# The low part of the bucket projection in PSUM rows of its own, joined on ScalarE and VectorE

### What is the reference?

```python
q_bits = (np.einsum('bhsd,dk->bhsk', q, proj) > 0)      # k_bits likewise; proj is (64, 6)
mask = q_bucket[:, :, :, None] == k_bucket[:, :, None, :]
scores = np.where(mask, scale * q @ k.T, -1e9)
attn = exp(scores - max) / (sum + 1e-9)
x = (attn @ v), heads side by side                       # (1536, 512)
h = x @ w_in;  x = (h * tanh(softplus(h))) @ w_out       # first layer, 512 -> 2048 -> 512
h = x @ w_in2; out = (P(h) / Q(h)) @ w_out2              # second layer, a ratio of polynomials
```

### What was edited?

The weights of the projection become 128 columns that hold the high part in the first 64 and the low part in the other 64. The high part of q (or k) times these weights gives high x high in PSUM rows 0 to 63 and high x low in rows 64 to 127; the low part of q (or k) is multiplied with the high columns, and zeros beside them. ScalarE copies rows 64 to 127 with the sign turned into `bit_low`, and VectorE compares rows 0 to 63 with it. `code` has 64 rows in place of 128. GpSimd's scaling, which had one operand for each row, now has two: it subtracts the constant as well.

```diff
-SETUP = 7
+SETUP = 11
...
+        bit_low = y_f[0:D, KT - 1, 0:HALF]
...
-        code = sb("code", [P, S], F32R, att)
+        code = sb("code", [D, S], F32, att)
...
-                    at = D * s + 32 * n
+                    at = 16 * s + 32 * n
...
-                for m, (w, y) in enumerate(((0, hi), (0, lo), (1, hi))):
-                    x = mm(bank[:, 0:HALF], pjm[:, 2 * n + w, :], y[:, half_cols[half]],
-                           start=n == 0 and m == 0, stop=n == 1 and m == 2)
+                for m, y in enumerate((hi, lo)):
+                    x = mm(bank[:, 0:HALF], pjm[:, 2 * n + m, :], y[:, half_cols[half]],
+                           start=n == 0 and m == 0, stop=n == 1 and m == 1)
...
+            def bits_part(i, half, bank=ps_r):
+                act.wait_ge(bit_mm, 2 * i + half + 1)
+                fn(bit_low, bank[D:P, 0:HALF], ACT.Copy, scale=-1.0).then_inc(bit_part, 1)
+
...
+                bits_part(0, 0)
+                act.wait_ge(r_ok, 1)
+                bits_part(0, 1, ps_t[:, 0, :])
                 exp(0, 0, 0)
                 exp(0, 0, 1)
...
+                    if s == 0 and t in (3, 5) and not (isinstance(i, int) and i == PAIRS - 1):
+                        bits_part(i + 1, t // 5)
...
-                nc.vector.tensor_scalar(code[:, half_cols[half]], bank[:, 0:HALF], 0.0, tab[:, P:P + 1],
-                                        ALU.is_gt, ALU.subtract).then_inc(r_ok, 1)
+                dve.wait_ge(bit_part, 2 * i + half + 1)
+                stt(code[:, half_cols[half]], bank[0:D, 0:HALF], 0.0, bit_low,
+                    ALU.add, ALU.is_gt).then_inc(r_ok, 1)
...
                 for n, sign in enumerate((-1.0, 1.0)):
-                    nc.vector.tensor_scalar(pjm[:, 2 * n, :], pj[:, n, :], sign, None, ALU.mult).then_inc(c_dve, 1)
-                dve.wait_ge(c_dve, 5)
+                    nc.vector.tensor_scalar(pjm[:, 2 * n, 0:D], pj[:, n, 0:D], sign, None, ALU.mult).then_inc(c_dve, 1)
+                    nc.vector.tensor_scalar(pjm[:, 2 * n + 1, 0:D], pj[:, n, 0:D], sign, None,
+                                            ALU.mult).then_inc(c_dve, 1)
+                    nc.vector.memset(pjm[:, 2 * n + 1, D:P].bitcast(F32), 0.0).then_inc(c_dve, 1)
+                dve.wait_ge(c_dve, 9)
                 for n, sign in enumerate((-1.0, 1.0)):
-                    stt(pjm[:, 2 * n + 1, :], pj[:, n, :], sign, pjm[:, 2 * n, :].bitcast(F32),
+                    stt(pjm[:, 2 * n, D:P], pj[:, n, D:P], sign, pjm[:, 2 * n, 0:D].bitcast(F32),
                         ALU.mult, ALU.subtract).then_inc(c_dve, 1)
...
-                ts(code[:], code[:].bitcast(F32), tab[:, P + 1:P + 2], 1.0, ALU.mult, ALU.mult).then_inc(code_ok, 1)
+                ts(code[:], code[:], tab[0:D, P:P + 1], tab[0:D, P + 1:P + 2], ALU.subtract, ALU.mult).then_inc(code_ok, 1)
```

More of the change, by code:

```diff
@@ L56 @@
 XL = 2
-SETUP = 7
+SETUP = 11
 DIST = 128
 def constant_table():
-    t = np.zeros((P, P + 2), np.float32)
+    t = np.zeros((P, P + 3), np.float32)
     t[:, :P] = np.eye(P)
+    t[:, P + 1] = 1.0
     for s in range(2):
[L67 to L70, removed]
+        t[16 * s + NBITS:16 * s + ROWS, P] = 1.0
+        t[32 + 16 * s:32 + 16 * s + NBITS, P] = 1.0
+        t[32 + 16 * s:48 + 16 * s, P + 1] = -BIG
+    t[:, P + 2] = -t[:, P] * t[:, P + 1]
     return t
@@ L112, in build @@
         o_part = sb("o_part", [P, 2, HALF], F32, att)
-        code = sb("code", [P, S], F32R, att)
-        tab = sb("tab", [P, P + 2], F32, att)
+        code = sb("code", [D, S], F32, att)
+        tab = sb("tab", [P, P + 3], F32, att)
         pjm = sb("pjm", [P, 4, P], F32R, att)
@@ L163, in build @@
         bit_mm = sem("bit_mm")
+        bit_part = sem("bit_part")
         code_ok, z_ok = sem("code_ok"), sem("z_ok")
@@ L338, in spread_code @@
                 for n, dst in enumerate((qa, ka)):
-                    at = D * s + 32 * n
+                    at = 16 * s + 32 * n
                     sp.dma_start(dst[D:D + ROWS, s, :].bitcast(F32),
-                                 code[at:at + ROWS, :].bitcast(F32)).then_inc(spread[s], 16)
+                                 code[at:at + ROWS, :]).then_inc(spread[s], 16)
             def next_pair(i):
@@ L1100 @@
             for r in range(2):
-                at = 64 * s + 32 * n + NBITS * r
+                at = 16 * s + 32 * n + NBITS * r
                 pj[s, :, n, at:at + NBITS] = inputs["proj"]
+                pj[s, :, n, D + at:D + at + NBITS] = inputs["proj"]
     laid["proj"] = pj.reshape(P, 2 * P)
```

### Where does the old version spend its time?

The page is one execution under the profiler, slowest core; times in us unless marked ns, Lnnn a source line. Parts: engine busy times, 40 slices in busy tenths (PEclk is TensorE's granted clock), DMA queues, the critical chain, the costliest instruction groups (busy, mean ns, idle before and its releaser), DMA issues.

```text
span 791.8 us, 12539 instructions
## 1 busy us (share of the span) xinstructions
PE 764.4 (97%) x3792; PEld 650.8 (82%) x3792; DVE 674.2 (85%) x747; ACT 585.2 (74%) x1073; POOL 579.1 (73%) x475
## 2 busy tenths in 40 slices
PE   4899999999999899999999999999999999999998
PEld 3799999999988788888888888888888888888886
DVE  3788888888886899988888789979999898859984
ACT  2688889888896677757655667779888787668774
POOL 2557676686653799978876699978987687747864
PEclk8999999999999999999999999999999999999999
DMA  7647547557340033100000012221200100010001
GB/s 201 152 99 185 153 105 180 141 119 183 83 118 1 16 91 107 53 1 2 1 0 1 1 46 61 62 74 36 71 26 1 54 1 0 1 42 13 1 1 53
DMA packets 35757, 50.19 MB, mean 63 GB/s; under 512 B 3840, under 2 KB 20480, under 8 KB 35712
## 3 DMA queue, kind: packets, MB, share of 16 engines
q1 hardware_dynamic: 35712, 49.63, 24.2%
HBM read 26.42 MB, written 3.15 MB: 37 GB/s over the span
## 4 chain that ended last, share of the span: by engine, by line
PE 91%; issue 2%; DVE 2%; ACT 1%; SPq 1%; DMA 1%; POOL 1%; DVEq 0%; ACTq 0%; POOLq 0%
PE bank L549 11%; PE bank L550 11%; PE bank L548 11%; PE ps_o L483 9%; PE ps_t L463 6%; PE ps_s L448 6%; PE bank L575 6%; PE bank L576 6%; PE bank L577 6%; PE bank L583 6%; PE bank L585 6%; PE bank L584 6%; PE ps_r L424 2%; DVE x_f L834 1%; SPq L329 1%
## 5 line engine op out<-in xcount | busy, mean ns | idle before, releaser
L1057 POOL TENSOR_TENSOR g_lo<-t_g,g_hi 128x512 fp32r<-128x512 f32 x96 | 125.2, 1304 | 68.6 <-ACT g_hi L733 68.6
L904 DVE RECIPROCAL bank<-t_d 128x512 f32<-128x512 f32 x48 | 160.9, 3351 | 15.7 <-ACT t_d L707 15.6
L915 DVE RECIPROCAL bank<-t_e 128x512 f32<-128x512 f32 x48 | 160.8, 3350 | 1.5 <-POOL t_e L1049 1.5
L814 DVE TENSOR_SCALAR_CACHE_REDUCE prob<-ps_s 128x768 f32<-128x768 f32 x96 | 91.6, 955 | 22.9 <-PE ps_s L448 20.3
L615 ACT ACTIVATE prob<-prob,nmax 128x768 f32<-128x768 f32 x96 | 90.3, 941 | 11.8 <-DVE prob L814 11.8
L550 PE MATMUL bank<-x_hi,w_b 128*128 128x512 f32 x240 | 94.7, 395 | 0.0
L549 PE MATMUL bank<-x_lo,w_b 128*128 128x512 f32 x240 | 94.7, 395 | 0.0
L548 PE MATMUL bank<-x_hi,w_b 128*128 128x512 f32 x240 | 94.7, 395 | 0.0
L825 DVE TENSOR_TENSOR pt_lo<-ps_t,pt_hi 128x384 fp32r<-128x384 f32 x160 | 81.4, 550 | 12.4 <-ACT pt_hi L633 11.6
L633 ACT ACTIVATE pt_hi<-ps_t 128x384 fp32r<-128x384 f32 x160 | 69.8, 490 | 29.2 <-PE ps_t L463 29.0
L463 PE MATMUL ps_t<-tab,prob 128*128 128x128 f32 x576 | 79.2, 273 | 0.8 <-DVE pt_lo L825 0.8
(11 more groups left out here) (123 smaller groups left out, 2077.2 us busy)
## 6 DMA issues: line engine op xcount, KB each, us to landing
w_raw<-moe_w_in_dram SPq DMA_DIRECT2D x32, 256.0 KB, 2.7
w_raw<-moe_w_out_dram SPq DMA_DIRECT2D x32, 256.0 KB, 2.8
q_raw<-q_dram SPq DMA_DIRECT2D x8, 384.0 KB, 4.2
k_raw<-k_dram SPq DMA_DIRECT2D x8, 384.0 KB, 4.6
qb<-q_hi SPq DMA_DIRECT2D x16, 192.0 KB
qa<-q_hi SPq DMA_DIRECT2D x16, 192.0 KB
qb<-q_lo SPq DMA_DIRECT2D x16, 192.0 KB
kb<-k_hi SPq DMA_DIRECT2D x16, 192.0 KB
```

Of the source, the lines that this page charges most:

```text
L814: nc.vector.tensor_scalar(prob[:, t % 3, :].rearrange("p (o k) -> p o k", o=2), ps_s[:, t % 2, :, 0:HALF], MASKED, FAR, ALU.min, ALU.min, ...
L904: nc.vector.reciprocal(inverse[:, :], t_d[:]).then_inc(rc_ok, 1)
L915: nc.vector.reciprocal(inverse[:, :], t_e[:, j, :]).then_inc(rc_ok, 1)
L1057: tt(g_lo[:, f % 4, :], t_g[:, f % 2, :], g_hi[:, f % 4, :].bitcast(F32), ALU.subtract).then_inc(gl_ok, 1)
```

### What were the times without the change?

| what | value |
|---|---|
| median of 3 runs | 796.54 us (796.53 to 796.62) |
| the profiled execution's own time | 793.63 us |
| its span in the trace | 791.8 us |
| TensorE matmul busy | 764.4 us (97%) |
| VectorE busy | 674.2 us (85%) |
| ScalarE busy | 585.2 us (74%) |
| GpSimd busy | 579.1 us (73%) |
| from 118 to 148 us: TensorE, VectorE, ScalarE, GpSimd busy | 29.35, 26.00, 25.69, 21.74 us of 30 |

### Faster or slower?

About level: a run takes 0.31% more time than it did.

The changed kernel took 797.83 us (median of 11 runs); the kernel before took 795.87 us beside it. The ratio is 1.0031, with a 95% interval from 1.0020 to 1.0042. The kernel is slower by 2.0 us going by the two medians, and by 2.5 us going by the ratio, which isn't formed from the two medians. The forecast was 794.3 us, a gain.

The account below looks back on a forecast made before the run. Attention was taken as narrowly bound by TensorE. A gain of 0.35 us a pair, 2.4 us in seven pairs, against 0.2 us lost in the opening, led to 794.3 us, range 791.9 to 797.0 us.

Parts of the forecast that it names:

- A removed matmul is worth 0.17 us and a pair gives 0.69 us back: Attention pairs: four of twelve projection matmuls go; six took 1.04 us; at most 4.9 us in the seven pairs behind the opening.
- 0.35 us a pair are left at the end, 2.4 us in seven pairs: Attention pairs: ScalarE's copies and VectorE's waiting comparisons take back much of the 0.69 us, leaving 0.35 us a pair.
- ScalarE's added microsecond fills its idle time and pushes its evictions: Each pair: two copies, about 1 us, fill idle 0.54 us and 0.5 of 0.76 us; VectorE delivers only 0.1 to 0.3 us earlier.
- The opening costs 0.2 us: Serial opening: copy, comparison, copy, comparison take about 2.2 us against 1.15 us, less removed matmuls of about 0.3 us each.
- The MLP layers are untouched: MLP layers: the prediction claimed the change leaves them untouched and gave no time for them.
- On the other side, a pair loses 0.3 us more than it gains, for 798.7 us in all: Pairs: copies before ScalarE's evictions, comparisons before VectorE's low parts, net 0.3 us loss; slower by over 0.2% had chance 0.14.

### Why was the prediction wrong?

Two steps of the prediction failed. It put the cost of GpSimd's scaling of `code` as it was before, and it left 0.35 us of the matmuls' gain in each pair, 2.4 us in all. The runs showed 2.0 us more for the first and nothing for the second.

The main cause of the slowdown is the first: the scaling, to which the change added a subtraction ahead of the multiplication. It took 2.93 us in place of 0.91, and in the opening, between the comparisons and the first DMA of `code`, all else waits for it. Put alone into the kernel before, it made that kernel slower by 0.21% (interval 0.12% to 0.30%), some 1.7 us, of the 0.31% that the whole change cost. With the subtraction left out of the changed kernel, the time was that of before (ratio 1.0003, interval 0.9993 to 1.0013).

- *A removed matmul is worth 0.17 us and a pair gives 0.69 us back.* Right as a count of TensorE's work: behind step 5 four matmuls took 0.71 us where six had taken 1.04.
- *Of this, 0.35 us a pair are left at the end, 2.4 us in seven pairs.* Nothing was left: the pair took 28.94 us before and 28.97 us after. With eight matmuls and no copies it took 28.67 us, so 0.43 of the 0.69 us went into waits of TensorE for VectorE's sum of the head's output, four in a pair where there had been two. With the copies running but not waited for it also took 28.66 us. Only when the comparison waits for the copy is the remaining 0.27 us gone: the chain then runs from the matmuls over the copy (0.50 us) and the comparison to the sum, and TensorE waits at its end, 0.68 us from matmul to matmul where an unbroken row takes 0.17.
- *ScalarE's added microsecond fills its idle time and pushes its evictions.* The copies did go into the idle time, and by themselves they cost 0.1 us a pair at most. The prediction saw that VectorE is late behind them, but had TensorE wait for the low parts. VectorE's work right behind the second comparison is the sum of the output, and for that TensorE waited. The prediction named no loss without the copies, yet that was the greater part (0.43 us against 0.27).
- *The opening costs 0.2 us.* For copies, comparisons and matmuls the traces don't decide this. From the first projection matmul to the start of the scaling it took 4.60 us before, but 5.04 us in the kernel that differs from it in the scaling alone, where each of the same twelve matmuls took 0.52 us or more (in the trace of before the last three took 0.34 each). With the copies it took 4.84 us in two kernels and 5.27 us in the changed kernel, in which k arrived later. What the term left out was the scaling's own 2.0 us.
- *The MLP layers are untouched.* They are, and yet they took between 529.8 and 532.4 us in the traces. So the span of one execution says less here than a median of many runs.
- *On the other side, a pair loses 0.3 us more than it gains, for 798.7 us in all.* The time came close to that by luck: the pairs neither gained nor lost, and the scaling in the opening cost the 2 us.

So the 2.0 us of the scaling stand against a measured 2.0 us (medians) to 2.5 us (ratio). The 0.03 us by which the changed kernel's pair is longer is no term: in five traces, of kernels with twelve matmuls or with eight and the copies waited for, the pair took 28.88 to 28.98 us. What is left open is the kernel that keeps the whole change but multiplies and adds: it was still 0.14% above the kernel before (0.04% to 0.25%), which the scaling's 0.07 us more doesn't explain.

### What carries over to other kernels?

When a change alters the operations of an instruction, cost that instruction anew, above all where it stands in a serial opening: 2 us on an engine that is idle a quarter of the time were nearly the whole result. A busy share of 97% does not make every matmul worth its time; see which engine would make TensorE wait next, and whether what is added comes to stand in that very chain. Here VectorE's sum stands behind the comparison in program order; a kernel with the sum ahead of it wasn't run.

### What did the runs show of the hardware?

A scaling of 768 columns on GpSimd took 0.90 to 0.98 us when it multiplied first and then multiplied or added, with one column or two, on 64 rows or 128. It took 2.77 to 2.93 us when its first operation was a subtraction and its second a multiplication, with columns or with constants. Between two tiles a subtraction is not slow: on 512 columns it took 1.31 us in the changed kernel's trace, a multiplication 1.31 and an addition 1.32. To subtract in a scaling, multiply first and add the negative product: in this form the whole change took 0.98 us there.

The table "Engine selection" (section 4.1) of the page "GPSIMD Engine Reference" in the Trainium skill, in its row on additions, multiplications and maxima, calls work with one input on GpSimd "roughly line-rate". These runs agree for multiplications and additions: 768 columns took 0.90 to 0.98 us, and VectorE's row extremes over 768 columns took 0.96 in the changed kernel's trace. Of a subtraction the row says nothing, and ahead of a multiplication it took three times as long here.

TensorE's granted clock was 1.00 between 28 and 58 us in the profiled execution of before and 0.94 in that of the changed kernel. These two pieces of the changed kernel's chain lie there, where the granted clock was 0.50 (from 31 to 33 us):

```profile
31.33 1.28 PE ps_t L466 x6
32.61 1.28 PE ps_s L451 x4
```

At the same place they took 0.66 and 0.70 us before, half as long: TensorE went through its first steps behind the opening at 1.2 GHz, after it had waited for GpSimd to split pair 1. In the execution of before the low clock lay earlier, at 0.80 between 14 and 28 us. Scores at 1.28 us stood there in the trace of every other kernel here, in that with eight matmuls alone as well, so it isn't a cost of the scaling. It is part of why the two spans differ by more than the medians.
